# Layer one, tokens 768 to 2303: seven block products for eight, in two rounds of 768 tokens

## What was changed

Layer one is done plainly, as before, for tokens 0 to 767 alone: 24 chunks, alternately 512 and 256 tokens wide, part by part. Tokens 768 to 2303 are done in two rounds of 768 tokens, six steps of 256 hidden features each. A step has two sets of seven products, one for the gate and one for the value (42 matmuls of 384 columns each), and the plain down product of the step before, 48 matmuls of 384 columns, in two halves, one behind each set. Each set has its own weight operands, with sums of blocks prepared as in layer two; the three rounds of layer two follow with the same code, and the token operands of a round are made during the round before. Since a round needs the tokens of later batches, 35 attention steps stand alone and 13 go beside the 24 plain chunks. The loops of the rounds are written out instead of `Fori`.

The diff, cut to its core:

```diff
-NBLK = -(-T // BLK)
-LAST = T - BLK * (NBLK - 1)
-EARLY = B - 1
-LATE = NBLK - EARLY
 PIECE = 512
 PARTS1 = FF1 // P
 PIECES1 = 3
 C2 = 2
 PARTS2 = FF2 // (C2 * P)
 PIECES2 = 4
-assert PARTS1 == GROUPS
-assert BLK <= S and EARLY < NBLK
-SENT1 = (EARLY + 1) * PARTS1
-CHUNKS1 = NBLK * PARTS1
-CHUNKS2 = NBLK * C2
-TILES1 = KC * CHUNKS1
 TB = 384
 PAIR = 2 * TB
-PAIRS = T // PAIR
-assert PAIRS * PAIR == T and C2 == 2 and KC == 4
-STEPS2 = PAIRS * PARTS2
+WIDTH = (BLK, PAIR - BLK)
+CHUNKS1 = 2 * PARTS1
+TILES1 = KC * CHUNKS1
+assert PAIR * (T // PAIR) == T and C2 == 2 and KC == 4 and S < PAIR < 2 * S
+XCOLS = (S, PAIR - S)
+ROUNDS = ((1, 1), (1, 2), (2, 0), (2, 1), (2, 2))
+STEPS_OF = tuple(PARTS1 // 2 if layer == 1 else PARTS2 for layer, _ in ROUNDS)
+FIRST_STEP = tuple(sum(STEPS_OF[:r]) for r in range(len(ROUNDS) + 1))
+STEPS1, STEPS = FIRST_STEP[2], FIRST_STEP[-1]
+ROUND_OF = tuple(r for r, steps in enumerate(STEPS_OF) for _ in range(steps))
+SETS1 = 2 * STEPS1
+SETS = SETS1 + STEPS - STEPS1
+FIRST_SET = tuple(2 * n if n <= STEPS1 else SETS1 + n - STEPS1 for n in FIRST_STEP)
...
-HIDDEN_ORDER = (0, 3, 1, 2)
+HIDDEN_ORDER = {1: (3, 0, 1, 2), 2: (0, 3, 1, 2)}
 CREDIT = KC
 EARLY_BANKS, LATE_BANKS = 2, 4
+SET_CHUNK = {20: 0, 22: 1}
+OPERAND_CHUNK = 12
...
-R_SSQ, R_SPREAD, R_SCALE, R_LOW, R_LAST = 6, 7, 8, 9, 10
-R_READY = 11
+R_SSQ, R_SPREAD, R_SCALE, R_LOW = 6, 7, 8, 9
 W_STEP, W_EVERY = 3, 6
-PROLOGUE = GROUPS + R_READY
+PROLOGUE = 3 * GROUPS - 1
+assert PROLOGUE + CHUNKS1 >= B * GROUPS + R_LOW
...
         pad_u = sb("pad_u", [P, 2 * BLK - 2 * TB])
+        gated = sb("gated", [P, 4, TB])
         hid2 = sb("hid2", [P, 4, TB])
-        pad_h = sb("pad_h", [P, 6 * BLK - 4 * TB])
...
+                    load_part1(part + 3)
+
+            def load_set(m):
+
+                for i in range(2):
+                    sp.wait_ge(w_split[i], PARTS1 + m)
+                    piece = weights1[2 * (m // 2 % (PARTS1 // 2)) + i, m % 2] if m < SETS1 else weights2[(m - SETS1) % PARTS2, i]
+                    sp.dma_start(raw_w[:, i, :], piece).then_inc(w_in[i], 16)
+
+            def load_out(n):
+
+                for c in range(C2):
+                    if c == 0 or n:
+                        sp.wait_ge(w_split[2 + c], n + (PARTS1 if c == 0 else 0))
+                    piece = weights1[2 * (n % (PARTS1 // 2)) + c, 2] if n < STEPS1 else weights2[(n - STEPS1) % PARTS2, 2 + c]
+                    sp.dma_start(raw_w[:, 2 + c, :], piece).then_inc(w_in[2 + c], 16)
...
+            load_set(0)
+            load_out(0)
+            load_set(1)
+            for n in range(STEPS1):
+                load_set(2 * n + 2)
+                if n + 1 < STEPS1:
+                    load_out(n + 1)
+                    load_set(2 * n + 3)
...
+            for c in range(CHUNKS1):
+                attention_step(*beside(c))
+                part = c // 2
+                if ends_load(c) and part + 2 < PARTS1:
+                    low1(part % 2, 0, part + 2)
+                    low1(part % 2, 1, part + 2)
+                if ends_load(c) and 1 <= part < PARTS1 - 1:
+                    low1((part + 1) % 2, 2, part + 1)
+                if c in SET_CHUNK:
+                    low_in(SET_CHUNK[c])
+            for n in range(STEPS1):
+                low_out(n)
+                low_in(2 * n + 2)
+                if n + 1 < STEPS1:
+                    low_in(2 * n + 3)
+            for n in range(STEPS1, STEPS):
+                if n + 1 < STEPS:
+                    low_in(gate_set(n + 1))
                 low_out(n)
 
...
             pe.wait_ge(probsT_copied, PROLOGUE - LAG_T)
 
+            for c in range(CHUNKS1):
+                batch, s, drain = beside(c)
+                gate(c)
+                if c:
+                    down(c - 1, (0, 1), EARLY_BANKS)
                 if s == R_SSQ:
                     wait_stored(batch, s, drain)
                     sum_squares(batch, xT_ps)
+                value(c)
                 if s == R_SPREAD:
                     wait_stored(batch, s, drain)
...
+            def multiply(bank, m, a, r, e, first, last):
+                slot = SLOT[r][e]
                 for k in range(2):
+                    mm = product(bank, weight(w2_hi, m, a, k), weight(w2_lo, m, a, k), 0,
                                  (slots_hi[:, slot, k, :], slots_lo[:, slot, k, :]), TB, first and k == 0, last and k == 1)
                 mm.then_inc(product_done, 1)
 
+            def begin_set(m, r):
+                a, b, c, _ = up_ps
+                begins = m == FIRST_SET[r]
                 for i in range(2):
+                    pe.wait_ge(w_split[i], PARTS1 + m + 1)
+                pe.wait_ge(s_split, m + 1)
                 if begins:
+                    pe.wait_ge(op_ready, OPERANDS * r + OPERANDS - 2)
+                if m > SETS1:
+                    pe.wait_ge(bank_read, m - SETS1)
+                elif m:
+                    pe.wait_ge((hidden, gated_done)[m % 2], 4 * ((m - 1) // 2) + 2)
+                multiply(a, m, A11, r, B11, True, False)
                 if begins:
+                    pe.wait_ge(op_ready, OPERANDS * r + OPERANDS - 1)
+                if m:
+                    pe.wait_ge(combined, COMBINED * m)
+                else:
+                    pe.wait_ge(hid_done, CHUNKS1 + 1)
+                multiply(b, m, S2, r, T2, True, True)
+                multiply(c, m, S3, r, T3, True, True)
+            def end_set(m, r):
+                a, b, _, d = up_ps
+                multiply(d, m, S1, r, T1, True, False)
+                pe.wait_ge(p1_copied, m + 1)
+                multiply(a, m, A12, r, B21, False, True)
+                pe.wait_ge(combined, COMBINED * m + U2)
+                if m == FIRST_SET[r]:
+                    pe.wait_ge(op_ready, OPERANDS * (r + 1))
+                multiply(b, m, A22, r, T4, True, True)
+                pe.wait_ge(combined, COMBINED * m + C22)
+                multiply(d, m, S4, r, B22, False, True)
+            def down2(n, j):
+                if j == 0:
+                    pe.wait_ge(w_split[2], PARTS1 + n + 1)
+                    pe.wait_ge(w_split[3], n + 1)
+                    pe.wait_ge(h2_ready, 4 * (n + 1))
+                for d in range(KC):
+                    pe.wait_ge(out_added, TILES1 + TILES2 * n + KC * j + d + 1)
+                    for c in range(C2):
+                        last = product(out_bank(d, LATE_BANKS), w2o_hi[:, n % 2, c, :], w2o_lo[:, n % 2, c, :], d * P,
+                                       (h2_hi[:, n % 2, 2 * j + c, :], h2_lo[:, n % 2, 2 * j + c, :]), TB,
+                                       c == 0, c == C2 - 1)
+                    last.then_inc(out_done, 1)
+            pe.wait_ge(silu_done, CHUNKS1)
+            pe.wait_ge(spread_copied, 2 * B)
+            begin_set(0, 0)
+            down(CHUNKS1 - 1, range(KC), LATE_BANKS)
+            end_set(0, 0)
+            begin_set(1, 0)
+            end_set(1, 0)
+            for n in range(1, STEPS1):
+                r = ROUND_OF[n]
                 for j in range(2):
+                    begin_set(2 * n + j, r)
+                    end_set(2 * n + j, r)
+                    down2(n - 1, j)
+            for n in range(STEPS1, STEPS):
+                r = ROUND_OF[n]
+                begin_set(gate_set(n), r)
+                end_set(gate_set(n), r)
+                for j in range(2):
+                    down2(n - 1, j)
+            for j in range(2):
+                down2(STEPS - 1, j)
 
...
+            def copy_first(m):
+                act.wait_ge(product_done, PRODUCTS * m + P1)
+                nc.scalar.activation(p1_sb[:, :], up_ps[0][:, 0:TB], ACT.Copy).then_inc(p1_copied, 1)
+            for c in range(CHUNKS1):
+                slot, part = c % 2, c // 2
+                batch, s, drain = beside(c)
+                activate(c, slot, gate_ps, ACT.Tanh)
                 if s == R_SPREAD:
                     copy_spread(batch - 1, 0, xT_ps)
+                hidden_high(c, slot)
                 norm_step(batch - 1, s)
                 if s == R_SPREAD:
                     copy_spread(batch - 1, 1, xT_ps)
                 attention_step(batch, s, 1, drain)
...
+            def gated_step(n):
+                m = 2 * n
+                copy_first(m)
+                high_out(n)
                 if n:
                     act.wait_ge(h2_ready, 4 * n)
+                else:
+                    act.wait_ge(out_done, TILES1)
+                for tile, which in ((3, C22), (0, None), (1, C21), (2, C12)):
+                    if which:
+                        act.wait_ge(combined, COMBINED * m + which)
+                        gate = gated[:, tile, :]
+                    else:
+                        act.wait_ge(product_done, PRODUCTS * m + P2)
+                        gate = up_ps[0][:, 0:TB]
+                    nc.scalar.activation(hid2[:, tile, :], gate, ACT.Tanh, scale=0.5).then_inc(tanh_done, 1)
+                next_operands(n, True)
```

(234 more changed lines are left out.)

463 lines of the change are left out of this document (165 added, 298 removed).

## The program it belongs to

```python
def reference(...):
    # q, k, v: (4, 8, 576, 64); heads 0 to 3 see a local band of 32, heads 4 to 7 every 32nd position
    scores = np.where(masks, scale * (q @ k.T), -1e9)
    attn_out = softmax(scores) @ v
    x = attn_out.transpose(0, 2, 1, 3).reshape(2304, 512)
    # layer one, d_ff = 1536
    xn = x / sqrt(mean(x * x) + 1e-6) * rms_g
    g = xn @ w_gate
    x = (g * sigmoid(g) * (xn @ w_val)) @ w_out
    # layer two, d_ff = 2048
    h = np.maximum(x @ w_in, 0.0)
    return (h * h) @ w_out2
```

## Baseline

| | before |
|---|---|
| median time | 952.86 us |
| profiled execution, time and span | 954.39 us, 952.6 us |
| PE busy, matmuls | 937.4 us (98%), 5224 |
| DVE busy | 631.1 us (66%) |
| ACT busy | 469.8 us (49%) |
| POOL busy | 493.9 us (52%) |
| granted clock, whole run | 0.996 |
| chain that ended last, share of PE | 92% |

### One profiled run, no edit

How to read it: one execution, slowest core, us unless ns; L and a number is a source line. 1 busy time by engine, 2 the same in 40 slices (tenths; PEclk the granted TensorE clock), 3 DMA queues, 4 the chain that set the end, 5 groups by cost and what they waited for, 6 DMA issues and landing times.

```text
span 952.6 us, 15241 instructions
## 1 busy us (share of the span) xinstructions
PE 937.4 (98%) x5224; PEld 851.0 (89%) x5224; DVE 631.1 (66%) x1155; ACT 469.8 (49%) x898; POOL 493.9 (52%) x402
## 2 busy tenths in 40 slices
PE   7999999999999999999999998999999999999998
PEld 5888888887888888888888898999999999999998
DVE  6876667857668655776865557775677665655555
ACT  4763345434444433533322337565766657565642
POOL 2444334635545455453332256867576766666551
PEclk9999999999999999999999999999999999999999
DMA  7622332243332222232122222213123212232211
GB/s 209 203 90 62 112 125 78 81 132 96 111 105 82 98 99 97 70 106 60 55 59 63 66 68 66 80 53 88 49 84 122 77 65 69 67 133 66 66 45 66
DMA packets 44656, 83.96 MB, mean 88 GB/s; under 512 B 5056, under 2 KB 6976, under 8 KB 44608
## 3 DMA queue, kind: packets, MB, share of 16 engines
q1 hardware_dynamic: 44176, 82.95, 27.9%
q10 hardware_dynamic: 432, 0.43, 0.1%
HBM read 78.64 MB, written 4.72 MB: 88 GB/s over the span
## 4 chain that ended last, share of the span: by engine, by line
PE 92%; DVE 2%; DMA 2%; ACT 1%; POOL 1%; issue 1%; SPq 1%; ACTq 0%; POOLq 0%; DVEq 0%
PE bank L628 81%; PE bank L543 3%; PE bank L567 3%; PE bank L555 1%; DMA raw_w<-weights 1%; PE bank L540 1%; PE bank L578 1%; DMA k_sb<-kT 1%; POOL w_lo L410 1%; PE bank L597 0%; PE bank L590 0%; DVE acc L1129 0%; ACT hid L1012 0%; ACT w_hi L863 0%; DVE x_lo L1061 0%
## 5 line engine op out<-in xcount | busy, mean ns | idle before, releaser
L410 POOL TENSOR_TENSOR w_lo<-raw_w,w_hi 128x512 fp32r<-128x512 f32 x168 | 217.1, 1313 | 299.3 <-ACT w_hi L863 299.3
L628 PE MATMUL bank<-x_hi,w_hi 128*128 128x384 f32 (+3 forms) x816 | 292.8, 359 | 0.6 <-ACT p_sb L991 0.6
L628 PE MATMUL bank<-x_hi,w_lo 128*128 128x384 f32 (+3 forms) x816 | 289.2, 354 | 0.0
L628 PE MATMUL bank<-x_lo,w_hi 128*128 128x384 f32 (+3 forms) x816 | 289.0, 354 | 0.0
L628 PEld LDWEIGHTS bank<-x_hi,w_lo 128*128 128x128 f32 x816 | 153.6, 188 | 15.7
L628 PEld LDWEIGHTS bank<-x_hi,w_hi 128*128 128x128 f32 x816 | 153.7, 188 | 15.1 <-ACT p_sb L991 0.9
L628 PEld LDWEIGHTS bank<-x_lo,w_hi 128*128 128x128 f32 x816 | 153.8, 188 | 13.7
L1129 DVE TENSOR_TENSOR acc<-bank,acc 128x512 f32<-128x512 f32 (+1 forms) x220 | 130.9, 630 | 52.7 <-PE bank L628 52.6
L628 PE MATMUL bank<-w_hi,w2o_hi 128*128 128x384 f32 x384 | 129.0, 336 | 1.9 <-DVE acc L1225 1.9
L410 POOL TENSOR_TENSOR w2o_lo<-raw_w,w2o_hi 128x512 fp32r<-128x512 f32 x48 | 68.7, 1452 | 118.4 <-ACT w2o_hi L863 118.4
L628 PE MATMUL bank<-w_hi,w2o_lo 128*128 128x384 f32 x384 | 129.0, 336 | 0.0
(11 more groups left out here) (78 smaller groups left out, 1381.8 us busy)
## 6 DMA issues: line engine op xcount, KB each, us to landing
raw_w<-weights SPq DMA_DIRECT2D x240, 256.0 KB, 2.8
q_sb<-qT SPq DMA_DIRECT2D x15, 288.0 KB, 3.3
k_sb<-kT SPq DMA_DIRECT2D x30, 144.0 KB, 4.2
v_sb<-v_local SPq DMA_DIRECT2D x8, 390.0 KB, 4.9
out<-acc SPq DMA_DIRECT2D x2, 1536.0 KB, 6.8
v_sb<-v_strided SPq DMA_DIRECT2D x8, 325.0 KB, 4.3
out<-acc SPq DMA_DIRECT2D x4, 384.0 KB, 2.4
mask_sb<-consts_bf ACTq DMA_DIRECT2D x1, 224.0 KB, 3.3
```

The costliest lines, as they stand in the source:

```text
L410: nc.gpsimd.tensor_tensor(lo, raw_w[:, i, :], hi.bitcast(F32), ALU.subtract).then_inc(w_split[i], 1)
L628: mm = nc.tensor.matmul(ps[:, 0:width], w[:, col:col + P], x, start=(first and p == 0), stop=(last and p == 2), skip_group_check=True)
```

## Timing with the edit

Slower: a run takes 6.3% more time than it did.

The changed kernel takes 1012.85 us (median of four, 1011.91 to 1014.61) against 953.37 us before in the same comparison: a ratio of 1.0626, interval 1.0607 to 1.0644. It is 59.5 us slower where 13 us less was forecast.

A forecast was written before the change was run, and what follows sets the result against it. TensorE was taken to bound the kernel wherever layer one runs. 19.8 us less from the matmul count, against costs of 3, 3 and 1 us, gave about 13 us net: 940 us, range 934 to 949 us.

The forecast's parts named there:

- The step that failed: Gated step with two sets: GpSimd needs about 17.5 us of TensorE's 22.9 us, so the weights should keep up.
- The rival that was named: Layer one's 24 sets each wait 1.5 us for split weights: 36 us against 19.8 gained, near 968 us; slower 0.08.
- The count of matmuls: Layer one on TensorE: 1296 512-column matmuls (293.8 us) go, 1584 384-column ones (274.0 us) come, 19.8 us less.
- The small terms: Costs set against the 19.8 us: 3 us normalisation, 3 us first three sets, 1 us narrow chunks.
- The last plain chunks: Narrow plain chunks of layer one that wait for the hidden low part: 1 us lost.
- moving twelve attention steps to stand alone: Attention steps taken from beside layer one's chunks: should cost little, 2.37 us beside a chunk against 2.28 us alone.
- The second normalisation alone: One more normalisation with no chunk beside it, losing PE time and clock: 3 us.
- the first three sets: Start of round one, with little down product to hide the gating chain and weight preparation: 3 us.

## Looking back

### Why the prediction was wrong

**The main cause.** VectorE's instructions with both inputs in SBUF were held up by GpSimd's: a low part of a hidden tile that started during an instruction of GpSimd's ended some 0.4 us after that one did. A gated step is one of the twelve steps of layer one with a gate set and a value set. At its end GpSimd started on the next value set's weights just as VectorE made the four low parts of the hidden tiles. They took 6.56 us in place of 2.2 in a step read row by row, and in eight steps a token operand of 2.0 to 3.1 us came behind them. The next U2, VectorE's sum that frees a product's bank for TensorE, stood behind both, and TensorE waited 42.9 us in eleven steps. After such a wait its granted clock was at 0.50 for some 3 to 6 us, so that the stretch from 316 to 600 us ran at 0.91 on average. With GpSimd made to wait until the low parts were done, and nothing else changed, the kernel took 953.44 us in place of 1012.85: 59.4 us, the whole of the loss against the kernel before. Between the two profiled executions TensorE's idle time fell from 66.7 to 27.5 us and its busy time, for the same 5512 matmuls, from 944.3 to 923.1 us: 39.2 us of waits, and 21.2 us that go with the lower clock.

The Trainium skill says so in "SBUF — State Buffer", section "Who interferes with whom": a VectorE instruction with two SBUF inputs contends with a GpSimd instruction that reads SBUF, and the order of issue decides which of the two is blocked. The trace agrees: the low part of a hidden tile, with two SBUF inputs, took 1490 ns on average in the gated rounds and 553 ns in layer two before, the additions with one input in PSUM 554 and 556 ns. In layer two before, the last low part of most steps starts 0.08 us ahead of an instruction of GpSimd's and keeps its 0.55 us.

**The step that failed.** The forecast asked whether GpSimd finishes in time: an estimated 17.5 us of work in a 22.9 us step, so it fits. It does fit, though the estimate was low: with GpSimd held back it is busy 19.64 of the 24 us from 388 to 412, about 19 us of a step; and in the changed kernel TensorE waited 0.5 us for it in all. What failed is that the sum took the engines as independent. It has no term for VectorE in the gated steps beyond the first sets, so VectorE's waits were put at nothing, without a reason. The price of a low part of the hidden tiles went from 553 ns in layer two before to 1490 ns, and that of the low part of a 768-column token operand from 1288 to 2177 ns; these stood ahead of U2 and made the 42.9 us of waits for it.

**The rival that was named.** The forecast's strongest way to slower was late split weights, 1.5 us for each of 24 sets, with a time near 968 us. The side was right and the mechanism was not: the wait was for VectorE, 3.9 us in each of eleven steps, and the clock came on top.

**The count of matmuls.** Right. The forecast took 1296 matmuls of 512 columns out and put 1584 of 384 columns in, for 19.8 us less. The paces (0.227 us and 0.173 us) are the same after. With GpSimd held back TensorE is busy with the layers' matmuls for 813.0 us in place of 832.1: 19.1 us less.

**The small terms.** They are why the kernel with GpSimd held back is at 953.4 us and not at the 940 us forecast, so the forecast would have missed its range of 934 to 949 us even without the main cause. Its profiled execution spans 950.6 us against 952.6 before, 2.0 us less where 12.8 were forecast. These are single executions, and the medians of that comparison are 953.44 and 952.71 us, so what follows shows where the time went and not each term to the tenth. The 10.8 us between are made up as follows.

- The last plain chunks: TensorE is idle for 7.7 us from 206 to 286 us, against 0.6 us in all the plain chunks before. That is 7.1 us more where 1 was given. The waits are for additions that stand behind token operands and scaling in VectorE's queue.
- Attention and its normalisations: the rest of TensorE's work is busy 110.1 us in place of 105.3. That is 4.8 us more; moving twelve attention steps to stand alone was given nothing.
- P1's copy behind ScalarE's weight sums: 3.5 us of waits after the first sets, from 340 to 600 us, given nothing. This wait belongs to the kernel with GpSimd held back.
- The second normalisation alone (2.8 us) and the first three sets (2.8 us) were given 3 us each, and the count of matmuls came out 0.7 us short: these were right.
- On the other side, 3.9 us of TensorE's idle time in the kernel before are gone that the sum did not count: 1.5 us in the first 40 us, and 2.4 us between the two layers.

**VectorE's order.** Moving the low parts behind the next step's U2 and C22 (a later sum of the same set), with GpSimd as it was, gave 999.47 us in one run: the wait left U2 and stood at the down product, 31.0 us. This reordering inside VectorE did not do what keeping GpSimd away did; no other order was run.

### What to carry to other kernels

When work is added to GpSimd, price VectorE again: list VectorE's instructions with two SBUF inputs, see in the timeline whether GpSimd pauses where they run, and take them at a multiple of their time where it does not, here 1.7 to 2.7 times. A helper that has slack should wait for the engine that the critical one waits for: one wait on GpSimd was worth 59.4 us. The busy shares do not show whether two engines fit: VectorE was busy for 86% of the gated rounds with the waits and for 83% (216.5 of 260 us) without them. Only the instructions on one clock show it.

### What the runs showed of the hardware

The stretch is a matter of overlap, not of the stage. With GpSimd made to run beside them in layer two, the same low parts went from 553 to 1278 ns, while the additions from PSUM stood at 547 ns. There it cost TensorE no wait, and the one run, 954.33 us, lies within the spread of the kernel without it (952.39 to 954.47). And TensorE's waits cost more than they last: the 4.3 us wait that ended at 402.33 was followed by about 5 us at a granted clock of 0.50, in which 2 us held 7 matmuls in place of 13.
